# First batch of a fused attention, FFT-mixing and gated MLP kernel: order of the weight loads, and which engine splits the weights

## What was changed

The first four loads of w1 are issued one slot later and the last ones of w2 earlier; two squares are done a slot in slots 5 to 8, so that w1's scale comes at slot 9 in place of 12; all low parts of w1 are VectorE's; ScalarE issues the value loads of local tiles 2 and 3 in slots 2 to 5; the sum for w2's scale is taken inside the sequence transform; GpSimd splits the first piece of w2 before the mix; TensorE waits for one piece more of w2 at each even slot.

```diff
-        WEIGHT_LOADS = {1: [0], 2: [1], 3: [2], 4: [3], 7: [4], 8: [5], 13: [8, 6], 14: [7]}
-        SQUARES = {4: 0, 5: 1, 6: 2, 7: 3, 8: 4, 9: 5, 10: 6, 11: 7, 12: 8, 13: 9, 14: 10, 15: 11}
-        W1_HIGH = {12: [0, 1], 13: [2], 14: [3], 15: [4], 16: [5]}
-        W1_LOW = {13: 0, 14: 2, 15: 4}
-        W2_NEEDED = {0: 1, 2: 2, 4: 4, 8: 8}
+        WEIGHT_LOADS = {2: [0], 3: [1], 4: [2], 5: [3], 7: [4], 8: [5], 11: [8, 6], 12: [7]}
+        SQUARES = {5: [0, 1], 6: [2, 3], 7: [4, 5], 8: [6, 7], 13: [8], 14: [9, 10], 15: [11], 16: [12, 13]}
+        W1_HIGH = {10: [0, 1], 11: [2, 3], 12: [4], 13: [5], 14: [6], 15: [7]}
+        FIRST_VALUES = {2: (2, 0), 3: (2, 1), 4: (3, 0), 5: (3, 1)}
+        W1_LOW = {11: [0, 1], 12: [2, 3], 13: [4], 14: [5], 15: [6], 16: [7]}
-        W1_AT = 12
+        W1_AT = 9
...
@@ SyncE: loads of the first batch's local tiles @@
-                window(b, 1, "v")
-                window(b, 2, "qk")
                 if opening(b):
-                    window(b, 2, "v")
-                    window(b, 3, "v")
+                    window(b, 2, "qk")
+                    window(b, 1, "v")
                     window(b, 3, "qk")
                     window(b, 4, "qk")
                     window(b, 4, "v")
...
@@ TensorE @@
-                    if s in W2_NEEDED:
-                        pe.wait_ge(w2_split, W2_NEEDED[s])
+                    if s < KF and s % 2 == 0:
+                        pe.wait_ge(w2_split, s // 2 + 1)
...
                     for g in range(2, 5):
                         spectrum_part(g, i, bank[g])
+                weight_sum(1)
                 pe.wait_ge(folded, 3)
...
                     for j in range(3):
+                        if j == 1:
+                            pe.wait_ge(w_chain, 6)
                         mix_feat(b, j)
-                        if j == 0:
-                            weight_sum(1)
...
@@ ScalarE @@
+            def first_value_loads(t, j):
+
+                act.wait_ge(zeroed, 6)
+                for dst, src in value_parts(0, t, j):
+                    act.dma_start(dst, src).then_inc(ld_v_first[t - 2], 16)
...
                 if c >= 2:
-                    act.wait_ge(w1_split[c % 2], c // 2)
+                    act.wait_ge(w1_split, c - 1)
...
                     if m is None:
+                        if s in FIRST_VALUES:
+                            first_value_loads(*FIRST_VALUES[s])
                         for c in WEIGHT_LOADS.get(s, []):
                             load_weights(c)
...
                 if m is None:
-                    for c in range(WCH + 4, WCH + 6):
+                    for c in range(WCH + 6, 2 * WCH):
                         weight_square(c)
                     for g in range(5):
                         spectrum(b, g)
-                    for c in range(WCH + 6, 2 * WCH):
-                        weight_square(c)
-                    for c in range(6, WCH):
-                        weight_high(c)
...
@@ VectorE @@
-                        if s in W1_LOW:
-                            weight_low(W1_LOW[s])
+                        for c in W1_LOW.get(s, []):
+                            weight_low(c)
                 if m is None:
                     nc.vector.memset(xT[:, :, 0:TAPS - 1], 0.0)
-                    weight_low(6)
+                    weight_scale(1)
                     combine(b, 0)
-                    weight_scale(1)
...
@@ GpSimd @@
-                if first:
-                    weight_low(1)
...
                     if t in FOLD_AFTER:
                         fold_even(b, FOLD_AFTER.index(t))
-                        if first:
-                            weight_low(2 * t - 1)
...
-                zero_rows(b, first)
+                zero_rows(b)
+                if first:
+                    pool.wait_ge(w_scale, 2)
+                    second_weights(0)
                 for j in range(3):
                     mix_rev(b, j)
                     inv_std(b, j)
                 if first:
-                    pool.wait_ge(w_scale, 2)
-                    for c in range(WCH):
+                    for c in range(1, WCH):
                         second_weights(c)
```

More of the change, by code:

```diff
@@ L168, in fused_kernel @@
         w_scaled = sem("w_scaled")
-        w1_split = [sem("w1_split0"), sem("w1_split1")]
+        w1_split = sem("w1_split")
         w2_high = sem("w2_high")
@@ L271, in values, with value_parts @@
             return vl[t % 2][:], ld_v[t % 2], used if opening(b) else b * (3 - t % 2) + t // 2
+        def value_parts(b, t, j):
+            heads = slice(H // 2 * j, H // 2 * j + H // 2)
+            for lo, rows in ((0, LQ), (LQ, LK - LQ)):
+                for s in range(2):
+                    yield (values(b, t)[0][LK * j + lo:LK * j + lo + rows, 2 * s:2 * s + 2, j].rearrange("r w h d -> r w (h d)"),
+                           v_win[b, t, LQ * s + lo:LQ * s + lo + rows, :, heads, :].rearrange("r w h d -> r w (h d)"))
         def keys(b, t):
@@ L411, in window @@
                 else:
-                    tile, landed, _ = values(b, t)
                     for j in range(2):
[L414 to L418, removed]
+                        for dst, src in value_parts(b, t, j):
+                            sp.dma_start(dst, src).then_inc(values(b, t)[1], 16)
             attend_loads(0)
@@ L613, in weight_sum @@
                 pe.wait_ge(w_squares, WCH * (i + 1))
-                mm((A[0], P[0])[i][:, 0:WCH], one.to_broadcast([128, 128]), wsum[:, i, :], start=True, stop=True).then_inc(w_all, 1)
+                mm((A[0], Y[2])[i][:, 0:WCH], one.to_broadcast([128, 128]), wsum[:, i, :], start=True, stop=True).then_inc(w_all, 1)
             def transposes(bank, src, r):
@@ L735, in _ @@
             step(0, None)
-            for done in w1_split:
-                pe.wait_ge(done, WCH // 2)
+            pe.wait_ge(w1_split, WCH)
             pe.wait_ge(ld_wvo, 32)
@@ L831, in load_weights @@
                     if c == 2 * KD + 1:
-                        for done in w1_split:
-                            act.wait_ge(done, WCH // 2)
+                        act.wait_ge(w1_split, WCH)
                     act.dma_start(w, dram.rearrange("(k p) f -> p k f", p=128)).then_inc(ld_wvo, 16)
+            def first_value_loads(t, j):
+                act.wait_ge(zeroed, 6)
+                for dst, src in value_parts(0, t, j):
+                    act.dma_start(dst, src).then_inc(ld_v_first[t - 2], 16)
             def weight_high(c):
@@ L887, in step @@
                             weight_high(c)
-                        if s in SQUARES:
-                            weight_square(SQUARES[s])
+                        for c in SQUARES.get(s, []):
+                            weight_square(c)
                     if b is not None and m is not None:
@@ L1067, in weight_scale @@
                 sc = wscale[:, i:i + 1]
-                nc.vector.tensor_reduce(t, (A[0], P[0])[i][:, 0:WCH], axis=AX.X, op=ALU.add).then_inc(w_chain, 1)
+                nc.vector.tensor_reduce(t, (A[0], Y[2])[i][:, 0:WCH], axis=AX.X, op=ALU.add).then_inc(w_chain, 1)
                 dve.wait_ge(w_chain, 5 * i + 1)
@@ L1089, in weight_low @@
                 nc.vector.scalar_tensor_tensor(out=wchunk(c, 1), in0=wchunk(c), scalar=wscale[:, 0:1], in1=wchunk(c, 0),
-                                               op0=ALU.mult, op1=ALU.subtract).then_inc(w1_split[0], 1)
+                                               op0=ALU.mult, op1=ALU.subtract).then_inc(w1_split, 1)
             def hidden_low(b, s):
@@ L1249, in _, with zero_rows @@
             pt = nc.gpsimd.tensor_tensor
-            def zero_rows(b, first):
-                if first:
-                    weight_low(1)
+            def zero_rows(b):
                 for t in range(NT):
                     if t == 2:
-                        if first:
-                            pool.wait_ge(w1_split[1], 1)
                         pool.wait_ge(x_sb, NT * b + 3)
@@ L1296, in step @@
                 if first:
-                    pool.wait_ge(w_scale, 2)
-                    for c in range(WCH):
+                    for c in range(1, WCH):
                         second_weights(c)
+                    pool.wait_ge(w2_split, WCH)
             def first_values(k):
@@ L1308, in first_values @@
                    ALU.add).then_inc(v_pooled, 1)
[L1310 to L1317, removed]
             def second_weights(c):
@@ L1322, in second_weights @@
                 nc.gpsimd.tensor_scalar(w, w, wscale[:, 1:2], None, ALU.mult).then_inc(w_scaled, 1)
-                pool.wait_ge(w_scaled, WCH // 2 + c + 1)
+                pool.wait_ge(w_scaled, c + 1)
                 nc.gpsimd.tensor_copy(high, w).then_inc(w2_high, 1)
```

## The program it belongs to

```python
# attention: pooled by 4 (full), plus a local band of +-3 positions
out_d = sm_attn(mean4(q), mean4(k), mean4(v));  out_up = np.repeat(out_d, 4, axis=2)
out_local = softmax(where(|i-j| < 4, q k^T * scale, -1e9)) @ v
x = out_up + out_local                       # -> (4, 576, 512)
# mixing by FFT, then a channel MLP
u = x + real(fft(fft(x, axis=1), axis=2))
un = (u - mean(u)) / sqrt(var(u) + 1e-6)
x = u + relu(un @ w_ch1) @ w_ch2             # 512 -> 2048 -> 512
# gated output
gate = sigmoid(causal_conv5(x, conv_w))
out = (gate * (x @ w_val)) @ w_out
```

## Where the time went without the edit

| what | us |
|---|---|
| median of 3 runs | 814.59 (813.22 to 815.72) |
| the profiled execution's own time | 811.06 |
| its span | 809.2 |
| TensorE busy in the span | 737.7 (91%) |
| first channel-MLP matmul (L539) starts | 127.75 |
| last piece of w2 done on GpSimd (L1328) | 179.6 |

### One profiled run, no edit

How to read it: one execution, slowest core, us unless ns; L and a number is a source line. 1 busy time by engine, 2 the same in 40 slices (tenths; PEclk the granted TensorE clock), 3 DMA queues, 4 the chain that set the end, 5 groups by cost and what they waited for, 6 DMA issues and landing times.

```text
span 809.2 us, 15617 instructions
## 1 busy us (share of the span) xinstructions
PE 737.7 (91%) x5960; PEld 546.8 (68%) x5960; DVE 403.7 (50%) x927; ACT 191.8 (24%) x417; POOL 148.8 (18%) x126
## 2 busy tenths in 40 slices
PE   1779755989999998999999998999999999999998
PEld 1555343777776776777776776787776777777776
DVE  3437276743653684643643684743643780113552
ACT  1336431222221212222221223222212122111101
POOL 7105569980100210000100210000100300000000
PEclk9999956999999999999999999999999999999999
DMA  9875046213100004513101105413100000000001
GB/s 292 239 171 175 25 137 156 49 29 77 28 1 31 31 30 138 98 29 75 30 1 31 31 29 151 85 29 79 25 2 1 1 29 30 2 1 1 2 15 45
DMA packets 42106, 49.15 MB, mean 61 GB/s; under 512 B 4784, under 2 KB 35568, under 8 KB 40944
## 3 DMA queue, kind: packets, MB, share of 16 engines
q1 hardware_dynamic: 33392, 31.69, 16.4%
q10 hardware_dynamic: 8640, 16.43, 5.9%
HBM read 43.38 MB, written 4.72 MB: 59 GB/s over the span
## 4 chain that ended last, share of the span: by engine, by line
PE 68%; POOL 10%; DVE 7%; SPq 5%; issue 4%; DMA 3%; ACT 1%; ACTq 0%; DVEq 0%; POOLq 0%
PE P L539 20%; PE Y L556 20%; PE P L668 4%; PE Y L657 4%; PE A L565 3%; PE Y L668 3%; SPq L416 3%; POOL w L1322 3%; POOL w L1326 2%; PE A L526 2%; PE A L519 2%; PE A L618 1%; SPq L408 1%; PE A L607 1%; PE A L462 1%
## 5 line engine op out<-in xcount | busy, mean ns | idle before, releaser
L539 PE MATMUL P<-unT,w_wv 128*128 128x288 f16 x1536 | 213.3, 290 | 10.3 <-DVE hT L1095 5.0
L556 PE MATMUL Y<-hT,w 128*128 128x288 f16 x1536 | 215.0, 286 | 3.9 <-POOL w L1328 2.4
L1095 DVE SCALAR_TENSOR_TENSOR hT<-P,hT 128x288 f16<-128x288 f32 x128 | 58.4, 457 | 263.0 <-ACT hT L779 263.0
L539 PEld LDWEIGHTS P<-unT,w_wv 128*128 128x128 f16 x1536 | 149.7, 99 | 55.7 <-issue 12.0
L556 PEld LDWEIGHTS Y<-hT,w 128*128 128x128 f16 x1536 | 144.8, 98 | 48.3 <-issue 9.6
L779 ACT ACTIVATE hT<-P 128x288 f16<-128x288 f32 x128 | 52.6, 411 | 198.9 <-PE P L539 198.8
L1131 DVE SCALAR_TENSOR_TENSOR gate<-xT,cw,gate 128x288 f32<-128x288 f32 x128 | 66.4, 519 | 4.5
L750 ACT ACTIVATE prob_or_un<-prob_or_un 73x288 f32<-73x288 f32 (+1 forms) x52 | 23.3, 448 | 128.7 <-DVE prob_or_un L968 128.7
L1261 POOL MEMSET x<- 1x512 f32 x4 | 2.1, 516 | 228.5 <-ACT x L768 228.5
L565 PE MATMUL A<-sdft,pair_or_folded 128*128 128x289 f32 (+5 forms) x102 | 32.8, 444 | 4.6 <-DVE pair_or_folded L1025 4.6
L297 POOL TENSOR_TENSOR x<-x,fb 128x256 f32<-128x256 f32 (+1 forms) x12 | 11.8, 987 | 116.7 <-DVE fb L1036 116.7
(11 more groups left out here) (169 smaller groups left out, 894.2 us busy)
## 6 DMA issues: line engine op xcount, KB each, us to landing
kl<-qk_win SPq DMA_DIRECT2D x38, 140.0 KB, 4.2
ql<-qk_win SPq DMA_DIRECT2D x19, 256.0 KB, 3.8
vl<-v_win SPq DMA_DIRECT2D x72, 65.0 KB
pair_or_folded<-qk_pool SPq DMA_DIRECT2D x8, 580.0 KB, 5.7
pair_or_spectrum<-qk_pool SPq DMA_DIRECT2D x8, 580.0 KB, 7.1
out<-ot ACTq DMA_DIRECT2D x32, 144.0 KB, 1.8
w_wv<-w_ch ACTq DMA_DIRECT2D x4, 1024.0 KB, 11.9
w<-w_ch ACTq DMA_DIRECT2D x4, 1024.0 KB, 6.6
```

The costliest lines, as they stand in the source:

```text
L539: last = mm(P[s % 2][:, 0:HN], w1s(k, f, wt), unT[:, ut, k, ha * HN:(ha + 1) * HN], start=k == 0 and wt + ut == 0, stop=k == KD - 1 and wt ...
L556: last = mm(Y[d][:, 0:HN], w2s(f, d, wt), hT[s % 3][:, ht, :], start=f == 0 and wt + ht == 0, stop=f == KF - 1 and wt == 1)
L1095: nc.vector.scalar_tensor_tensor(out=hT[s % 3][:, 1, :], in0=P[s % 2][:, 0:HN], scalar=0.0, in1=hT[s % 3][:, 0, :], op0=ALU.max, op1=ALU.s ...
```

## Measured

New time over old: 0.9842, so faster.

| | before | after |
|---|---|---|
| median of 4 runs, same chip, us | 815.11 (813.22 to 815.72) | 801.45 (799.19 to 803.41) |
| ratio, 95% interval | | 0.9842 (0.9809 to 0.9874) |
| the profiled execution's own time / its span, us | 811.06 / 809.2 | 802.28 / 800.5 |
| first channel matmul (first batch) | 127.75 | 121.03 |
| last piece of w2 done | 179.6 | 165.7 |

What follows compares the result with a forecast made beforehand. TensorE was taken to run nearly without a gap after the first batch, so only an earlier start of free-running channel-mixing matmuls pays. Gains of 21 us less 4.5 of costs gave about -16.5, or 798 us, range 787 to 808.

Steps and rivals of the forecast that it cites:

- the wait for a fold: First batch, TensorE's 4.6 us wait for a fold: claimed to end once GpSimd loses its w1 pieces.
- about 4 us for the mix: Reversed half of the mix on GpSimd: claimed to gain about 4 us ahead of it, without GpSimd's w1 pieces.
- Waits for w2: First batch, TensorE's 2.4 us wait for w2: claimed removed by waiting per piece and starting w2 work earlier.
- the wait for keys in the opening: TensorE's 2.8 us wait for a key tile: claimed gone, the tile about 11 us earlier with 16 value loads on ScalarE.
- waits for pooled inputs: Opening, TensorE waiting for pooled values and pooled q and k: loading w1 a slot later gains 7 of 16.4 us.
- ScalarE's issues and squares: Cost: some 13 us of issuing in four slots and two squares a slot, 2.5 us of it on the path.
- VectorE's four more pieces: Cost: four more pieces at 1.28 us, 5.1 us in all, 1.5 counted in the attention slots.
- the early first piece of w2: Cost: first w2 piece standing before the mix on GpSimd, 0.5 us.
- The danger that the forecast named: ScalarE's issues stall on saturated DMA engines, holding back exponentials and copies: 20 us, giving about 818 us; slower given 0.06.

## Looking back

### Why the prediction was right in the sum and wrong in how it comes about

The forecast was 798 us (787 to 808), 16.5 us faster: 21 us of gains less 4.5 of costs. The measured time is 801.45, 13.7 us faster, ratio 0.9842 (0.9809 to 0.9874).

**The main cause of the gain is that GpSimd no longer makes low pieces of w1 on the way from the folds to the mix.** With this part alone the old kernel took 805.94 us beside 813.12, ratio 0.9892 (0.9859 to 0.9926), about two thirds of the whole, and the first channel matmul came 7.6 us earlier. The forecast had 4.6 us for the wait for a fold and about 4 us for the mix, 8.6 together: right in mechanism and nearly in size. In the changed kernel the stretch from the first matmul of the sequence transform to the first channel matmul took 40.5 us in place of 47.2, though 2.3 us of the fold's wait remain. With the four odd pieces put back on GpSimd in the changed kernel, two of them between the folds, the first channel matmul came 2.4 us later, and the time was 805.56 us, ratio 0.9916 (0.9891 to 0.9941).

**Waits for w2: 2.4 us forecast; right, and worth more where the rest is faster.** In the old kernel with w1's low pieces moved to VectorE and nothing else, TensorE reached the slot where it needs all eight pieces of w2 earlier, while GpSimd was still at work on the last, and waited 4.0 us, with a granted clock of 0.66 from 170 to 180 us, most of which lies behind the wait. With the wait per piece added, that wait was gone, the first loop step took 179.1 us and not 184.6, and the kernel 800.92 us beside 811.15, ratio 0.9877 (0.9830 to 0.9924): two small parts of the change reach the whole within the intervals. The timed medians alone don't part this kernel from the one with the first part only; the 5.5 us are read from one trace of each. The first piece of w2 ahead of the mix had no part in it: with that piece behind the mix again TensorE never waited for w2.

**The step that failed is the wait for keys in the opening: with 16 value loads on ScalarE "the key tile comes about 11 us earlier and its 2.8 us go".** The step before it, 7 of the 16.4 us of waits for pooled inputs, nearly held: they shrank by 6.1 us, and the first local tile came 4.8 us earlier. But that lead did not last. The waits for keys grew from 2.8 to 10.2 us, tile 3 came 4.2 us later than before, and at the sequence transform both kernels stood at 80.56 us. What the forecast left out is that the DMA engines carry all of it: w1, which moved later, and the DFT tables and the last half of w2, which moved two slots earlier, meet the keys, and the engines stay full until 65 us. Keys took 11.4 us from issue to landing, 3.7 before. With only the tables and the last half of w2 loaded two slots later the keys took 4.6 us, the first channel matmul came 7.9 us earlier, and the kernel took 795.77 us, ratio 0.9785 (0.9751 to 0.9820). What w1's later slot does by itself was not isolated. With the value loads back on SyncE the first channel matmul moved by 0.4 us only (802.72 us, ratio 0.9896, 0.9823 to 0.9969, too wide to part it from the changed kernel). The Trainium skill says the same in "DMA: Bandwidth & Descriptors", section "Issuing engines are not separate DMA queues": transfers started by different engines run on the same 16 DMA engines and interleave, and a second issuing engine saves only the time of issuing. The runs agree: 12.1 us of issuing were moved to ScalarE and nothing was gained.

**The costs.** The forecast took off 2.5 us for ScalarE's issues and squares, 1.5 for VectorE's four more pieces and 0.5 for the early first piece of w2. The 2.5 us can't be seen by themselves. The danger that the forecast named, that ScalarE's issues stall while the DMA engines are full, did not come: the 16 issues took 12.1 us, 0.76 each. The 1.5 us were not visible either: with them on VectorE and nothing else changed, tile 4's scores and the transform both came 0.5 us earlier, as tile 3's had. The early first piece of w2 costs 1.8 us in place of 0.5: with it behind the mix again the feature transform began within 0.1 us of where it did, but the reversed half of the mix 2.0 us earlier, and the first channel matmul came at 119.26 in place of 121.03, and no wait for w2 came in its place (798.63 us, ratio 0.9822, 0.9787 to 0.9856). Beside that piece's subtraction and copy on GpSimd two of VectorE's additions of two SBUF operands took 1.04 and 1.27 us; the next two of the same shape, at 104.57 and 104.92 us, took 0.43. The Trainium skill ("SBUF — State Buffer", section "Who interferes with whom") has it that a VectorE tensor_tensor with both inputs in SBUF contends with GpSimd's reads; these rows agree. Not every such pair was slowed, though: in the kernel before, the same two additions ran beside GpSimd's 2.89 us scaling of a piece of w1 and took 0.46 and 0.42 us.

**Why the total held in spite of it: luck.** From tile 4's scores to the transform the changed kernel needed 11.1 us and not 14.9, because TensorE's matmuls ran at nearly double speed from about 69.5 us (the same pair of 73x512 in 1.12 and not 2.08 us). The forecast has no such term; it cancels the late tiles. It appeared in all five kernels with the new opening and in neither of the two that added only parts to the old one. What makes it come there was not isolated. It was over at the transform, whose first four matmuls took 2.26 us, as good as the 2.30 before. The traces settle 8.7 us of span (6.3 up to the first loop step, 3.3 in it, 0.2 in the second, and 1.0 given back later); the remaining 5 us of the difference between the medians lie between executions and stay open.

### What to carry to other kernels

When loads are reordered, count what all queues together put into the DMA engines in the stretch where the next tile is awaited: a bulk load moved two slots forward cost more there than the moved issues could gain. Take side work off an engine that stands between two steps of a serial chain first, and look at once for the wait that becomes the next limit; here it was the coarse wait for w2, which grew from 2.4 us to 4.0. An early piece of "free" work on such an engine is not free unless it ends before the chain gets there.

### What the runs showed of the hardware

- Keys of 140 KB took 3.7 us from issue to landing with a DMA share of 0.62 in the ten microseconds of their issue, and 11.4 us with a share of 0.99 to 1.09. Issues stall too: in the changed kernel two issues of keys at 14.19 us held SyncE for 11.86 us, where two such issues at 54.24 us of the kernel before took 1.28.
- The record's granted clock reads 1.00 for the whole opening, while in the changed kernel one and the same pair of float32 matmuls took 2.08 us until 66 us and 1.12 us from 70 us on. The lengths of like matmuls tell which of the two levels (1.2 and 2.4 GHz) TensorE runs at; the granted clock of the opening did not. From 80 to 90 us it read 1.00 before and 0.52 after, while the transform's first four matmuls took 2.30 and 2.26 us. Before the rise at about 69.5 us TensorE had waited 4.8 us for keys until 62.8 and then worked nearly without a gap; in the kernel before it had waited 2.8 us until 58.6 and worked on likewise, with no rise before the transform. The records don't tell the two apart.
- After TensorE had waited 4.0 us for w2, twelve 128x288 float16 matmuls took 3.04 and then 2.85 us, and 1.63 again some 6 us later: this wait cost more than its own length. After a wait of 2.4 us at the same place in the kernel before the same twelve took 1.63 us at once.
- Two kernels with the same code up to the first channel matmul reached it at 120.12 and 118.66 us. In the later one the four 128x289 float32 matmuls of the second fold took 2.30 us, in the other 1.24: when the clock rises differs between executions of the same code (here on two chips), so differences of a microsecond between two single traces say little.
